# First tile's FFN in two passes of 256 tokens, with the rest of its attention inside the half steps

## What was changed

The first tile's FFN runs as two passes of 16 half steps over 256 tokens each: batches 0 and 1, then 2 and 3. Ahead of it stand only the slots of batches 0 and 1 and slot (0, 2, 0). The other 27 slots, up to (2, 0, 3), go one each into 27 of the 32 half steps; in them TensorE takes an odd slot behind `down`, and VectorE updates the state behind `low_g`. The diagonal coefficients of the first three half tiles come with 8 loads for two batches in place of 8 for each. SyncE's order of loads and the stage places of the late weight pieces change; the last two weight pieces are cast inside the first half steps. All later tiles keep their steps.

```diff
+FIRST_HALVES = 3
+HALF = TOK // 2
+AHEAD = BATCH
...
 
+        def place_of(layer, k):
+
+            if layer == 0 and k < 2 * RAW:
+                return k % RAW
+            return (k - 2 * RAW * (1 - layer)) % STAGE
...
+            def load_first_diag(half):
+
+                need(sp, S["y_done"], 4 * half)
+                ready(16 * (half + 1), "c_stored")
+                for n in range(NBLK):
+                    lo = n * BLK
+                    sp.dma_start(a_sb[lo:lo + BLK, :, :, lo:lo + BLK].rearrange("j x h i -> j (x h) i"),
+                                 c_d[half, :, :, n].rearrange("x h j i -> j (x h) i")).then_inc(S["diag_early"], 16)
...
             ready(2, "dt_chain")
             load_dt(2, 2)
             store_coef(0)
-            load_diag(0, 0, 0)
+            load_first_diag(0)
             ready(2 * DOUBLE + 2, "dt_chain")
             load_dt(3, 3)
-            load_diag(1, 0, 1)
             sp.wait_ge(S["prod_own"], 3)
             ready(1, "prod_ready")
             sp.dma_start(nat[:], nat_d[2]).then_inc(S["nat_loaded"], 16)
             store_x(0, 0)
             store_x(0, 1)
-            store_coef(1)
-            load_weight(13)
             ready(2, "y_done")
             load_v(2, 0)
             ready(4 * DOUBLE + 2, "dt_chain")
             load_dt(4, 0)
-            load_diag(2, 1, 0)
             store_x(1, 0)
+            store_x(1, 1)
+            store_coef(1)
+            load_weight(13)
+            sp.wait_ge(S["w_lo_ready"], 4 * RAW)
+            load_first_x(slice(0, HALF), AHEAD // 2, "x_early")
+            load_first_diag(1)
+            load_v(3, 1)
             load_weight(14)
-            store_x(1, 1)
-            load_weight(15)
-            ready(4, "y_done")
-            load_v(3, 1)
             ready(6 * DOUBLE + 2, "dt_chain")
             load_dt(5, 1)
-            load_diag(3, 1, 1)
-            store_x(2, 0)
-            store_x(2, 1)
+            load_weight(15)
             ready(6, "y_done")
             load_v(4, 0)
             ready(8 * DOUBLE + 2, "dt_chain")
             load_dt(6, 2)
-            sp.wait_ge(S["w_lo_ready"], 4 * PIECES)
-            load_first_x(slice(0, TOK - C), BATCH - 1, "x_early")
-            store_x(3, 0)
-            store_x(3, 1)
-            load_first_x(slice(TOK - C, TOK), BATCH, "x_loaded")
             store_coef(2)
-            load_diag(4, 2, 0)
-            ready(8, "y_done")
-            load_v(5, 1)
-            load_diag(5, 2, 1)
             sp.wait_ge(S["prod_ready"], 3 * SUMS)
             sp.dma_start(nat[:], nat_d[3]).then_inc(S["nat_loaded"], 16)
+            load_first_diag(2)
+            load_first_x(slice(HALF, TOK), BATCH, "x_loaded")
+            load_v(5, 1)
             layers(sp, ffn)
             sp.wait_ge(S["z_stored"], 16 * (2 * TILES + KC - 1))
...
+            def step(layer, v, f, slots, end=False, after=None, halves=False):
+
+                follow = (layer, v, f + 2) if f < FC - 2 else (layer if after is None else after, v + 1, f + 2 - FC)
+                if not end or f < FC - 2:
+                    gate(*follow)
+                for i, b, s in slots:
+                    if not halves:
+                        update(i, b, s)
+                    double(i, b, s)
+                    sums(i, b, s)
+                if not end or f < FC - 2:
+                    low_g(*follow[1:])
+                if halves:
+                    for i, b, s in slots:
+                        update(i, b, s)
...
+            def first_tile():
+                for v in range(2):
+                    for f in range(FC):
+                        if f == FC - 3 and v == 0:
+                            low_first_x(slice(HALF, TOK), 2, 1)
+                        elif f == FC - 3:
+                            for c in range(KC):
+                                low_x(1, c)
+                        step(0, v, f, FIRST_SLOTS.get(v * FC + f, ()), halves=True)
+                dve.wait_ge(S["down_done"], 2 * FC)
+                finish(0)
...
-            for b in range(BATCH):
+            for b in range(2):
                 for s in range(4):
                     double(0, b, s)
-                    if 4 * b + s < 4 * BATCH - 1:
-                        sums(0, b, s)
-            low_first_x(slice(0, TOK - C), 0, 2)
-            low_first_x(slice(TOK - C, TOK), 2, 1)
-            double(1, 0, 0)
+                    sums(0, b, s)
+            double(0, 2, 0)
+            sums(0, 2, 0)
+            low_first_x(slice(0, HALF), 0, 2)
             gate(0, 0, 0)
-            update(1, 0, 1)
-            sums(0, BATCH - 1, 3)
             low_g(0, 0)
-            double(1, 0, 1)
             gate(0, 0, 1)
-            double(1, 0, 2)
             low_g(0, 1)
-            update(1, 0, 3)
-            for s in range(4):
-                sums(1, 0, s)
             layers(dve, ffn)
...
+            def step(layer, v, f, slots, end=False, after=None, halves=False):
+
+                follow = (layer, v, f + 2) if f < FC - 2 else (layer if after is None else after, v + 1, f + 2 - FC)
+                late = [(i, b, s) for i, b, s in slots if halves and s % 2 == 1]
+                if not end or f < FC - 2:
+                    expo(*follow)
+                for i, b, s in () if late else slots:
+                    slot(i, b, s)
+                if not end or f < FC - 2:
+                    high_g(*follow[1:])
+                for i, b, s in late:
+                    slot(i, b, s)
+
...
+            def first_tile():
+                for v in range(2):
+                    for f in range(FC):
+                        if v == 0 and f in FIRST_WEIGHTS:
+                            high_weight(0, FIRST_WEIGHTS[f])
+                        if f == FC - 3 and v == 0:
+                            high_first_x(slice(HALF, TOK), 1, "x_loaded")
+                        elif f == FC - 3:
+                            for c in range(KC):
+                                high_x(1, c)
+                        step(0, v, f, FIRST_SLOTS.get(v * FC + f, ()), halves=True)
+                act.wait_ge(S["down_done"], 2 * FC)
+                finish(0)
...
                     slot(0, (gr + 1) // 2, 2 * ((gr + 1) % 2))
                 first_state(gr)
                 slot(0, gr // 2, 2 * (gr % 2) + 1)
-            slot(1, 0, 0)
-            high_first_x(slice(0, TOK - C), 2, "x_early")
-            high_first_x(slice(TOK - C, TOK), 1, "x_loaded")
+            high_weight(0, EARLY + AHEAD)
+            slot(0, 2, 0)
+            high_first_x(slice(0, HALF), 2, "x_early")
+            high_weight(0, EARLY + AHEAD + 1)
             expo(0, 0, 0)
-            slot(1, 0, 1)
             high_g(0, 0)
             expo(0, 0, 1)
-            slot(1, 0, 2)
             high_g(0, 1)
-            slot(1, 0, 3)
             layers(act, ffn)
...
+                p, of, cols = f // 2, slice(128 * (f % 2), 128 * (f % 2) + 128), columns(v)
+                h = h_ps[f % 2][:, cols]
...
+                    nc.tensor.matmul(h, win_hi[:, p, c, of], x_hi[:, c, cols], start=(c == 0), stop=False)
+                    nc.tensor.matmul(h, win_hi[:, p, c, of], x_lo[:, c, cols], start=False, stop=False)
+                    ins = nc.tensor.matmul(h, win_lo[:, p, c, of], x_hi[:, c, cols], start=False, stop=(c == KC - 1))
...
+            def first_tile():
+                for v in range(2):
+                    for f in range(FC):
+                        if f < FC - 2:
+                            up(0, v, f + 2, v == 0)
+                        else:
+                            up(0, v + 1, f + 2 - FC, False)
+                        for i, b, s in FIRST_SLOTS.get(v * FC + f, ()):
+                            if s % 2 == 0:
+                                slot(i, b, s)
+                        down(0, v, f, v == 0)
+                        for i, b, s in FIRST_SLOTS.get(v * FC + f, ()):
+                            if s % 2 == 1:
+                                slot(i, b, s)
+
...
             slot(0, 0, 0)
             slot(0, 0, 2)
-            for gr in range(2 * BATCH):
+            for gr in range(AHEAD):
                 b, j = gr // 2, gr % 2
                 keys_values(b // 2, gr, b % 2, j, kv_early[j], 2)
                 values(b // 2, gr, b, j)
-                if gr < 2 * BATCH - 1:
-                    slot((gr + 2) // 8, (gr + 2) // 2 % BATCH, 2 * ((gr + 2) % 2))
+                if gr < AHEAD - 2:
+                    slot(0, (gr + 2) // 2, 2 * ((gr + 2) % 2))
+            slot(0, 2, 0)
             up(0, 0, 0, True)
-            slot(1, 0, 1)
             up(0, 0, 1, True)
-            slot(1, 0, 2)
-            slot(1, 0, 3)
             layers(pe, ffn, written_out=True)
...
+def columns(v):
+
+    if isinstance(v, int) and v < 2:
+        return slice(HALF * v, HALF * v + HALF)
+    return slice(0, TOK)
...
-EARLY_DOUBLINGS = (((1, 3), (1, 4), (1, 5), (1, 6)), (), ((2, 0), (2, 1), (2, 2)), ())
```

(140 more changed lines are left out.)

36 lines of the change are left out of this document (16 added, 20 removed).

## The computation

```python
for t in range(S):                       # attention: r, k, v, w [4, 8, 768, 48], u [8, 48]
    cur = np.einsum('bhd,bhe->bhde', u[None] * kt, vt)
    y[:, :, t] = np.einsum('bhd,bhde->bhe', rt, state + cur)
    state = wt[:, :, :, None] * state + np.einsum('bhd,bhe->bhde', kt, vt)
x = y.transpose(0, 2, 1, 3).reshape(B * S, H * D)
h = x @ w_in;  x = np.where(h > 0, h, np.exp(np.minimum(h, 0)) - 1) @ w_out        # first FFN layer
h = x @ w_in2; return (h * (1 / (1 + np.exp(-h)))) @ w_out2                        # second
```

## Where the time went without the edit

| what | value |
|---|---|
| time, median of 3 (lowest to highest) | 1011.32 us (1009.26 to 1011.69) |
| profiled execution: its time, its span | 1011.98 us, 1010.0 us |
| busy: TensorE, weight loads, VectorE, ScalarE, GpSimd | 949.1, 764.8, 566.7, 505.9, 229.9 us |
| mean granted TensorE clock | 0.967 of full |
| 128x512 FFN matmuls, six lines of 576 | 389 to 404 ns each |
| their weight loads (LDWEIGHTS 128x128) | 188 to 190 ns each |
| starts of three matmuls of one `down`, at full clock | 137.62, 137.85, 138.09 us |
| four 48-wide matmuls over 128 columns, first start to next group's | 136.31 to 136.53 us |
| the chain that ended last: TensorE, GpSimd, VectorE, DMA | 88%, 4%, 2%, 2% of the span |

### Its profile

One profiled execution on the slowest core, in us unless ns is written; L12 is line 12 of the kernel. 1 busy time (PEld: TensorE's weight loads), 2 busy tenths in 40 slices (PEclk: granted clock), 3 DMA queues, 4 the chain that ended last, 5 costly groups with the idle time before them and its releaser, 6 DMA issues.

```text
span 1010.0 us, 24581 instructions
## 1 busy us (share of the span) xinstructions
PE 949.1 (94%) x9296; PEld 764.8 (76%) x9296; DVE 566.7 (56%) x1058; ACT 505.9 (50%) x1414; POOL 229.9 (23%) x166
## 2 busy tenths in 40 slices
PE   3754699999999999999999999999999999999998
PEld 2533577777877777787778888888888888888887
DVE  7992677776788777678634334343343433433433
ACT  2764456765675676567565455443332333323322
POOL 3791653333415233341000022420000000000000
PEclk9755989999999999999999999999999999999999
DMA  9653333342343334234101312311010010010000
GB/s 265 181 149 92 98 87 91 75 123 65 85 125 97 89 77 123 63 94 113 32 10 36 110 32 79 95 62 63 1 62 2 0 62 0 6 57 0 31 1 32
DMA packets 66629, 72.28 MB, mean 72 GB/s; under 512 B 32608, under 2 KB 47328, under 8 KB 65120
## 3 DMA queue, kind: packets, MB, share of 16 engines
q1 hardware_dynamic: 55408, 61.76, 21.9%
q10 hardware_dynamic: 11120, 9.14, 3.3%
HBM read 55.93 MB, written 14.94 MB: 70 GB/s over the span
## 4 chain that ended last, share of the span: by engine, by line
PE 88%; POOL 4%; SPq 2%; issue 2%; DMA 2%; DVE 2%; ACT 0%; POOLq 0%; ACTq 0%
PE acc_ps L980 14%; PE acc_ps L984 13%; PE h_ps L962 13%; PE acc_ps L982 13%; PE h_ps L964 13%; PE h_ps L963 13%; PE a_ps L886 3%; PE a_ps L931 2%; PE a_ps L936 2%; SPq L231 1%; PE a_ps L899 1%; PE a_ps L896 1%; PE a_ps L913 1%; DMA rk<-dt_dram 1%; POOL prod L396 1%
## 5 line engine op out<-in xcount | busy, mean ns | idle before, releaser
L962 PE MATMUL h_ps<-x_hi,win_hi 128*128 128x512 f32 x576 | 227.2, 394 | 14.9 <-DVE x_lo L599 9.2
L619 DVE TENSOR_TENSOR g_lo<-h_ps,g_hi 128x512 fp32r<-128x512 f32 x192 | 132.3, 689 | 187.4 <-ACT g_hi L785 187.3
L980 PE MATMUL acc_ps<-g_hi,wout_hi 128*128 128x512 f32 x576 | 232.5, 404 | 0.0
L785 ACT CAST g_hi<-h_ps 128x512 fp32r<-128x512 f32 x192 | 112.8, 587 | 234.9 <-PE acc_ps L984 208.7
L963 PE MATMUL h_ps<-x_lo,win_hi 128*128 128x512 f32 x576 | 226.2, 393 | 0.0
L964 PE MATMUL h_ps<-x_hi,win_lo 128*128 128x512 f32 x576 | 226.0, 392 | 0.0
L984 PE MATMUL acc_ps<-g_hi,wout_lo 128*128 128x512 f32 x576 | 225.1, 391 | 0.0
L982 PE MATMUL acc_ps<-g_lo,wout_hi 128*128 128x512 f32 x576 | 224.2, 389 | 0.0
L962 PEld LDWEIGHTS h_ps<-x_hi,win_hi 128*128 128x128 f32 x576 | 109.2, 190 | 40.1 <-issue 17.5
L612 DVE TENSOR_TENSOR h_ps<-h_ps,g 128x512 f32<-128x512 f32 x96 | 67.1, 699 | 109.4 <-ACT g L776 109.4
L980 PEld LDWEIGHTS acc_ps<-g_hi,wout_hi 128*128 128x128 f32 x576 | 108.1, 188 | 26.8 <-issue 6.1
(11 more groups left out here) (104 smaller groups left out, 947.4 us busy)
## 6 DMA issues: line engine op xcount, KB each, us to landing
nat<-nat_dram SPq DMA_DIRECT2D x11, 1152.0 KB, 7.6
rk<-dt_dram SPq DMA_DIRECT2D x48, 192.0 KB, 4.1
stage<-wt_dram SPq DMA_DIRECT2D x17, 384.0 KB, 3.1
a_sb<-coef_dram SPq DMA_DIRECT2D x384, 2.0 KB
wb<-dt_dram SPq DMA_DIRECT2D x48, 96.0 KB, 4.0
v_sb<-v_dram SPq DMA_DIRECT2D x24, 192.0 KB, 4.3
z_dram<-ys SPq DMA_DIRECT2D x6, 768.0 KB, 4.4
xn<-z_dram SPq DMA_DIRECT2D x6, 768.0 KB, 5.4
```

What stands on the lines that cost most here:

```text
L619: nc.vector.tensor_tensor(g_lo[:, f % 2], h_ps[f % 2][:], g_hi[:, f % 2].bitcast(F32), ALU.subtract).then_inc(S["g_lo_ready"], 1)
L785: nc.scalar.copy(g_hi[:, f % 2], h_ps[f % 2][:]).then_inc(S["g_hi_ready"], 1)
L962: nc.tensor.matmul(h_ps[f % 2][:], win_hi[:, p, c, cols], x_hi[:, c], start=(c == 0), stop=False)
L980: nc.tensor.matmul(acc_ps[m][:], wout_hi[:, f // 2, f % 2, cols], g_hi[:, f % 2], start=(f == 0), stop=False)
```

## A guess before measuring

TensorE was taken as the limit from about 126 us. Half steps: 74 plus 104 gives 178, plus 4 for clock and 7 for coupling, 189, against 203 before: 14 us earlier, so 1011 - 14 = 997 us, range 985 to 1009.

## On the chip

| | before | changed |
|---|---|---|
| median of 17 runs (lowest to highest) | 1012.17 us (1007.76 to 1014.77) | 1018.28 us (1013.84 to 1022.90) |
| profiled span | 1010.0 us | 1016.4 us |
| granted clock, mean | 0.967 | 0.971 |
| busy: TensorE, VectorE, ScalarE, GpSimd | 949.1, 566.7, 505.9, 229.9 us | 951.9, 570.9, 511.9, 228.9 us |
| chain: TensorE, VectorE, ScalarE | 88%, 2%, 0% | 85%, 6%, 3% |

A forecast was written before the change was run, and what follows sets the result against it.

The forecast's parts named there:

- x would be ready near 71 us in place of 93: Start of the first tile's FFN: up needs only batches 0 and 1, so it can start near 71 us, not 93.
- weight loads hide behind 256 columns: TensorE's matmuls in the half steps: weight loads seem hidden, so 256 columns should cost half of 0.23 us.
- The way to a slower kernel that the prediction named: Half steps: unhidden weight loads make 576 matmuls 0.19 us each, not 0.115; 43 us more, ending near 1040; slower overall 0.09.
- the old first tile ended at 203: Kernel before, first tile: its steps end at 126.1 + 14 x 5.51 = 203 us.
- 27 slots and 32 half steps take 104 us of TensorE, 4 for the clock and 7 of coupling to VectorE: First tile's half steps: 104 us from about 74, plus 4 for low clock and 7 of coupling, ending at 189.
- The 7 us of coupling: First tile's half steps: 7 us added because VectorE needs near 15 us per four slots and half steps, as TensorE does.
- nothing changes behind the first tile: Later tiles: nothing changes, and TensorE passes the 14 us gain on to the end, 1011 - 14 = 997.

## Review

### Why the prediction was wrong

It foresaw 997 us (985 to 1009) with a chance of 0.84 of faster; the changed kernel took 1018.28 against 1012.17.

- **That x would be ready near 71 us in place of 93: right, 2 us to the good.** `up`, the matmuls that open an FFN step, ran first at 68.52, not at 92.68, and the third `up`, with which the loop of steps begins, at 73.12, where 74 had been said.
- **That weight loads hide behind 256 columns: right, nearly.** Such matmuls start 0.120 us apart, where half of 0.23 had been used; over 576 of them the difference is 3 us. The way to a slower kernel that the prediction named, 0.19 us each, did not occur.
- **That the old first tile ended at 203: 3 us early.** It ended at 205.94. The sum took the `up` that stalled until 126.11 for the third; it was the fifth, the third having started at 107.61. The 14 steps that the sum counted from it are right for the fifth, but they took 79.8 us and not 77: the first matmuls behind the stall started 0.43 us apart in place of 0.23.
- **That 27 slots and 32 half steps take 104 us of TensorE, 4 for the clock and 7 of coupling to VectorE: this is the step that failed.** These terms make 115 us; the half steps took 139.9, to 212.98 and not to 189. The 7 us of coupling came from comparing VectorE's amount of work with TensorE's. That amount was right: 14.8 us busy in 18.7 us for one group of four half steps (141.80 to 160.49), where near 15 had been said. The prediction didn't look at where, in VectorE's order, the instruction stands that TensorE waits for.
- **That nothing changes behind the first tile: right.** From the first coefficient matmuls of tile 1's own steps to the end it is 801.2 us, against 801.9 before.
- **The main cause, shown:** the change moved VectorE's update of the attention state behind its look-ahead work (doubling of decay products, coefficient sums) and `low_g`, the low part of the FFN's intermediate, in the half steps. One PSUM buffer holds a slot's coefficients, new state terms and output, so the next coefficient matmuls wait for that update; they waited 17.2 us in 10 waits for it. With the update alone put back ahead of the doubling the kernel took 1003.45 us, 14.8 us less by the ratios to the kernel before (0.9919 against 1.0066), and the wait was gone; the half steps took 127.3 us in place of 139.9. The same move alone in the full-width steps of the kernel before cost 23 us (1035.42 against 1012.32).
- **The clock:** in the changed kernel the granted clock was 0.86 and 0.85 of full from 150 to 200, in stretches in which TensorE waited for the updates; these are means of the levels 1.2 and 2.4 GHz. With the update first it was 1.00 and 0.93 there. Part of the 14.8 us may thus be the clock's. An estimate of its size: in the half steps the changed kernel ran 53 matmuls of 256 columns at the low level, with 0.213 us from start to start in place of 0.120, which is 4.9 us; with the update first 7 of these and 7 of 512 columns (0.43 in place of 0.23) ran so, which is 2.0. That makes 3 us at most, as part of it may lie in waits; it was not measured by itself.
- **What was left, against the forecast of 997:** 6 us in the kernel's time, and 12 in the half steps (127.3 against 115); the old tile's later end and the earlier `up` hid the rest of that by luck. With the update first and VectorE's copies of intermediate products left out too, which the result needs, the kernel took 997.17 us and its half steps 121.6. So that part of VectorE's work accounts for some 6 us, and that the time is then the forecast's is a coincidence. In the half steps of that kernel 7 us above the 115 stay: 3 of them are the matmuls at 0.12 us, some 2 the two full-width `up`s of the next tile that the last half steps hold, and what the others are was not isolated. Some of those copies ran beside GpSimd and were stretched, with the update first to as much as 1.99 us from 0.43.
- **ScalarE's copies are not the limit:** with 13 of the 15 coefficient copies of each coefficient slot in the half steps left out of the changed kernel it took 1016.88 us, as good as unchanged. **Nor is the place of the slots with keys times values on TensorE:** with these ahead of `down` (the matmuls that close a step) too, ScalarE's output copy ahead of `high_g`, and the update first, it took 1005.07 us, not told apart from the 1003.45 with the update alone.

So the change without this one move pays, 8 us by the ratio 0.9919 (0.9903 to 0.9936); the move took these and 7 us more.

### What to carry to other kernels

When a step is made shorter, look on every engine for the instruction that frees a single buffer, and count what stands ahead of it in that engine's order; a busy share of 73% (95.6 of 131 us of VectorE from 73 to 204 here) says nothing of that. Put such a release ahead of work that only has to be done by some later step. If that engine's stream between two releases is longer than the other engines' work in that time, the stream sets the period: 11.2 us for a pair of half steps with much doubling, where TensorE had some 7, and 18.7 us for four half steps here, where TensorE had about 14 (4 x 18 matmuls at 0.12 and 4 slots at 1.42).

### What the runs showed of the hardware

VectorE's copies out of the product tile take longer beside a GpSimd instruction. From the changed kernel's timeline (start us, us, engine line, what):

```profile
155.99 1.86 POOL L417 TENSOR_TENSOR prod<-nat 128x768 f32<-128x768 f32 x1 [2.25 <-DVE coef L512]
...
156.63 1.51 DVE L561 COPY e<-rk 112x512 f32<-112x512 f32 x1
...
158.77 0.43 DVE L563 COPY e_rk<-rk 112x512 f32<-112x512 f32 x1
```

A GpSimd multiply runs from 155.99 to 157.85, and the VectorE copy begun at 156.63 takes 1.51 us; the copy at 158.77, with no GpSimd beside it, takes 0.43. Both are listed as 112x512, and with the update first the copy of the same line as the long one took 0.43 us at 165.04, again with no GpSimd beside it. From 73 to 205 in the changed kernel the 22 copies with no GpSimd instruction beside them took 0.42 or 0.43 us, and the 6 others 0.52 to 1.51. With the update first 7 copies had one beside them and took 0.52 to 1.99 us, the longest begun at 149.11 beside a GpSimd multiply from 148.96. Each of these 13 ended 0.28 or 0.29 us behind the end of a GpSimd instruction. By the Trainium skill, page "SBUF — State Buffer", section "SBUF: two separate sides", VectorE and GpSimd share a port pair under an exclusive lock that is held for a whole instruction, where VectorE's has two SBUF inputs or runs in a two-port mode. The trace agrees with such a lock, with 1.51 against 0.43 us and the ends 0.28 to 0.29 us behind GpSimd's; that this copy runs in that mode no run here shows.

Matmuls with weights of 128x128, listed as f32, started 0.120 us apart at 256 columns (73.34 to 74.18 in the changed kernel, seven times) and 0.227 at 512 (206.17 to 207.76 in the kernel before, seven times), at full clock, and 0.213 at 256 columns (69.30 to 71.00, eight times) where the granted clock was 0.50 of full (68.5 to 72.5). The Trainium skill, page "TensorE: Matmul & The Clock Gate", section "Back-to-back issue gap", has columns / 2.4 + 2.5 ns for one matmul alone. By it, an estimate is 0.109 and 0.216 us; the traces have 0.120 and 0.227, and the measurement decides.
